# Attention outputs and state sums on halves of TensorE's columns

**Trace summary.** The page is one execution under the profiler, slowest core; times in us unless marked ns, Lnnn a source line. Parts: engine busy times, 40 slices in busy tenths (PEclk is TensorE's granted clock), DMA queues, the critical chain, the costliest instruction groups (busy, mean ns, idle before and its releaser), DMA issues.

```text
span 980.3 us, 13041 instructions
## 1 busy us (share of the span) xinstructions
PE 946.6 (97%) x5050; PEld 815.9 (83%) x5050; DVE 448.1 (46%) x732; ACT 302.8 (31%) x561; POOL 354.8 (36%) x322
## 2 busy tenths in 40 slices
PE   7888999899999999999999999999999999999998
PEld 6877999889988888888888888888888888888886
DVE  4566546656555554455532444333333333333332
ACT  2323222222322232232224543233233332332322
POOL 5234333323223232222324764434334334343332
PEclk8777999999999999999999999999999999999999
DMA  5721113111311111112011320010010010100101
GB/s 162 212 46 33 33 34 63 35 33 33 65 33 33 33 33 33 33 37 49 13 65 32 97 66 1 1 33 1 1 33 1 0 33 1 33 1 1 32 1 33
DMA packets 21101, 37.02 MB, mean 38 GB/s; under 512 B 2160, under 2 KB 14448, under 8 KB 21040
## 3 DMA queue, kind: packets, MB, share of 16 engines
q1 hardware_dynamic: 21040, 36.19, 15.7%
HBM read 31.47 MB, written 4.72 MB: 37 GB/s over the span
## 4 chain that ended last, share of the span: by engine, by line
issue 43%; PE 32%; POOL 20%; DVE 3%; DMA 1%; SPq 0%; ACT 0%; POOLq 0%; DVEq 0%; ACTq 0%
POOL g_lo L303 16%; PE h_ps L670 4%; PE y_ps L670 4%; PE y_ps L672 4%; PE y_ps L671 4%; PE h_ps L672 4%; PE h_ps L671 4%; PE a_ps L640 2%; POOL x_lo L310 2%; POOL w_lo L283 2%; PE a_ps L616 1%; PE a_ps L636 1%; PE a_ps L628 1%; DVE prod L467 1%; DVE inv L474 1%
## 5 line engine op out<-in xcount | busy, mean ns | idle before, releaser
L303 POOL TENSOR_TENSOR g_lo<-g,g_hi 128x512 fp32r<-128x512 f32 (+2 forms) x208 | 251.7, 1210 | 507.5 <-ACT g_hi L391 503.9
L384 ACT ACTIVATE g<-h_ps 128x512 f32<-128x512 f32 (+2 forms) x208 | 117.6, 565 | 493.9 <-PE h_ps L672 475.4
L670 PE MATMUL y_ps<-g_lo,w_hi 128*128 128x512 f32 (+2 forms) x624 | 234.4, 376 | 8.9 <-POOL g_lo L303 8.8
L670 PE MATMUL h_ps<-x_lo,w_hi 128*128 128x512 f32 (+2 forms) x624 | 240.9, 386 | 0.1
L672 PE MATMUL h_ps<-x_hi,w_lo 128*128 128x512 f32 (+2 forms) x624 | 234.2, 375 | 0.0
L671 PE MATMUL h_ps<-x_hi,w_hi 128*128 128x512 f32 (+2 forms) x624 | 233.9, 375 | 0.0
L672 PE MATMUL y_ps<-g_hi,w_lo 128*128 128x512 f32 (+2 forms) x624 | 233.3, 374 | 0.0
L671 PE MATMUL y_ps<-g_hi,w_hi 128*128 128x512 f32 (+2 forms) x624 | 233.3, 374 | 0.0
L531 DVE SCALAR_TENSOR_TENSOR g<-g 128x512 f32<-128x512 f32 x96 | 66.4, 692 | 248.7 <-ACT g L384 248.7
L670 PEld LDWEIGHTS y_ps<-g_lo,w_hi 128*128 128x128 f32 x624 | 118.2, 189 | 30.8 <-POOL g_lo L303 6.5
L524 DVE SCALAR_TENSOR_TENSOR g<-g,slopes,h_ps 128x512 f32<-128x512 f32 (+2 forms) x112 | 74.8, 669 | 142.9 <-ACT g L384 142.3
(11 more groups left out here) (69 smaller groups left out, 565.7 us busy)
## 6 DMA issues: line engine op xcount, KB each, us to landing
qka_sb<-qka SPq DMA_DIRECT2D x44, 288.0 KB, 4.8
y_all<-w SPq DMA_DIRECT2D x16, 384.0 KB, 6.4
qka_sb<-w SPq DMA_DIRECT2D x16, 384.0 KB, 3.1
v_sb<-v SPq DMA_DIRECT2D x24, 192.0 KB, 5.1
y<-y_all SPq DMA_DIRECT2D x18, 256.0 KB, 2.4
qka_sb<-qka SPq DMA_DIRECT2D x4, 192.0 KB, 4.2
qka_sb<-qka SPq DMA_DIRECT2D x4, 96.0 KB, 3.0
slopes<-slopes_in SPq DMA_DIRECT2D x1, 8.0 KB, 4.8
```

The costliest lines, as they stand in the source:

```text
L303: nc.gpsimd.tensor_tensor(g_lo[:, s % G_RING, 0:w_], g32[:, s % G32_RING, 0:w_], g_hi[:, s % G_RING, 0:w_].bitcast(F32), ALU.subtract).the ...
L384: nc.scalar.activation(g32[:, s % G32_RING, 0:w_], h_ps[s % 2][:, 0:w_], ACT.Relu, scale=-1.0 if first else 0.5, bias=0.0 if first else 0. ...
L670: nc.tensor.matmul(out_, wh, lo, start=start, stop=False)
```

**Timings so far.**

- median of 3 runs: 977.68 us (975.34 to 981.53)
- the profiled execution's own time: 981.99 us
- its span: 980.3 us
- mean granted TensorE clock: 0.977 of full speed
- PE (TensorE matmul) busy: 946.6 us, 97%
- PEld (weight load) busy: 815.9 us, 83%
- DVE (VectorE) busy: 448.1 us, 46%
- POOL (GpSimd) busy: 354.8 us, 36%
- ACT (ScalarE) busy: 302.8 us, 31%

**Reference program.**

```python
# q, k, v, alpha: (4, 8, 768, 48), float32
for t in range(S):
    state = alpha[:, :, t, :, None] * state + np.einsum('bhd,bhe->bhde', k[:, :, t], v[:, :, t])
    y[:, :, t] = np.einsum('bhd,bhde->bhe', q[:, :, t], state)
x = y.transpose(0, 2, 1, 3).reshape(3072, 384)
h = x @ w_in                                   # 384 -> 2048
x = (np.maximum(h, 0.0) + alpha * np.minimum(h, 0.0)) @ w_out
h = x @ w2_in
g = np.where(h >= 1, h, np.where(h <= -1, 0.0, (h + 1) ** 2 / 4))
out = g @ w2_out
```

**Modification.** In "mix", the outputs of 128 tokens are computed as two matmuls of 64 tokens each: the weights are 64 columns of q or of the masked scores, and the result goes to partitions 0 to 63 or 64 to 127 of the bank. The state sums of a pair, before one matmul with 112 weight columns and 96 moving ones, become one per head, with 48 weight columns and 48 moving ones, written to partitions 0 to 47 or 64 to 111. These per-head sums are the blocks that the state update reads; the blocks of one head's keys with the other's values are no longer computed. Waits and increments are the same.

```diff
+HALF = 64
...
                     for h in range(PAIRS):
-                        last = nc.tensor.matmul(scores_bank(u, 1)[0:ROWS, 2 * HD * h:2 * HD * (h + 1)], k_tok[:, h],
-                                                v_of(u)[:, 2 * HD * h:2 * HD * (h + 1)], start=True, stop=True)
+                        for e in range(2):
+                            r, c = slice(ODD * e, ODD * e + HD), slice((2 * h + e) * HD, (2 * h + e + 1) * HD)
+                            last = nc.tensor.matmul(scores_bank(u, 1)[r, c], k_tok[:, h, r], v_of(u)[:, c], start=True, stop=True)
                     last.then_inc(state_summed, 1)
                 fresh = u % CHUNKS == 0
                 if not fresh:
                     pe.wait_ge(state_done, 2 * states_before(u))
+
+                halves = [slice(HALF * i, HALF * (i + 1)) for i in range(2)]
                 for h in range(PAIRS):
                     if not fresh:
-                        nc.tensor.matmul(scores_bank(u, 0)[:, 2 * HD * h:2 * HD * (h + 1)], qka[0:ROWS, 0, h],
-                                         state[0:ROWS, h], start=True, stop=False)
+                        for t in halves:
+                            nc.tensor.matmul(scores_bank(u, 0)[t, 2 * HD * h:2 * HD * (h + 1)], qka[0:ROWS, 0, h, t],
+                                             state[0:ROWS, h], start=True, stop=False)
                     for e in range(2):
                         c = slice((2 * h + e) * HD, (2 * h + e + 1) * HD)
-                        last = nc.tensor.matmul(scores_bank(u, 0)[:, c], att[:, e, h], v_of(u)[:, c], start=fresh,
-                                                stop=fresh or e == 1)
+                        for t in halves:
+                            last = nc.tensor.matmul(scores_bank(u, 0)[t, c], att[:, e, h, t], v_of(u)[:, c], start=fresh,
+                                                    stop=fresh or e == 1)
                 last.then_inc(outputs_done, 1)
```

**Estimate beforehand.** The prediction took TensorE, busy 97% of the span, as the bound: 1.34 us less per mix stage times 24 is 32 us, minus 5 us for changes into and out of the halved array, leaves 27 us: 950 us, range 932 to 988.

**Outcome.** Faster: a run takes 3.2% less time than it did.

The changed kernel takes 946.39 us (median of 4 runs, 945.83 to 946.68); the kernel before, in the same comparison, 976.51 us. The ratio is 0.9684, with a 95% interval from 0.9644 to 0.9724: 30.1 us less. The profiled execution has a span of 944.1 us at a mean granted clock of 0.989.

The account below looks back on a forecast made before the run.

Parts of the forecast that it names:

- The pace of the stage: In the mix stage, 3.39 us: paced by loading weights, in proportion to weight columns (112 against 128), not by moving columns.
- The overlap factor: In mix, column halves overlap like the row halves of the scores stage, factor 0.63: stage 2.05 us, 1.34 us less.
- The cost of changing into the halved array: At mix borders: 0.1 us for each change into and out of the halved array, an estimate, 5 us in all.
- All 24 units alike: Mix of every attention unit: the 1.34 us saved in the full-clock unit shown, times 24, gives 32 us.
- On the path that sets the end: TensorE has nothing to wait for around mix, so all 32 us saved lie on the path that sets the end.
- The other side: In mix: 69 ns is a floor per load and matmul, 1.0 us more per stage, 1002 us; slower by over 1% 0.17.

**Why the prediction was right.**

It said 950 us, faster, and 946.39 us was measured, where the kernel before took 976.51 us.

**The main cause.** The changed stage ("mix", the state sums and outputs of an attention unit) was paced by loading weights: about 108 ns for the 128 weight columns of each float32 matmul of its outputs, and not by the 48 or 96 columns that move. Cut into column halves that alternate, the load of one half goes on beside the other half's load and matmul, and twice the number of matmuls take less time: 0.40 us for the outputs of a pair of heads in place of 0.67 us, 2.10 us for a full stage in place of 3.39 us. That it is the overlap, and not the smaller size, is shown by the same matmuls in another order. With neighbours in the same half the stage took 3.60 us and the launch 980.19 us, against 946.39 us with alternating halves.

**The pace of the stage.** The prediction read the old stage as paced by weight loads because the starts lay about as far apart with 48 as with 96 moving columns. This was right. Had the 48 moving columns set the pace, the starts would have been some 20 to 40 ns apart (0.43 ns a column, or 0.83 ns, by the two readings of the run with 384 moving columns). The Trainium skill, "TensorE: Matmul & The Clock Gate", section "LDWEIGHTS (loading the stationary operand)", says that a load goes by its columns, at 1.2 per ns. By that, 128 columns take 107 ns and this case's trace agrees with 108 ns a matmul in a mix without state (1.73 us for 16); 64 columns take 53 ns, and with neighbours in the same half 56 ns were measured (1.80 us for 32).

**The overlap factor.** The prediction borrowed 0.63 from the scores stage, which alternates between halves of the rows (69 ns against 109), and came to 34 ns for an output matmul, 26 ns for a state sum and 2.05 us for a stage. Measured: 35 ns (1.70 us for 48), 25 ns and 2.10 us. The sizes are right, but in part by luck. The 69 ns are a mean over a short run with slow ends: its first and its last step are 0.21 and 0.20 us long. Between them the scores matmuls of the kernel before start in pairs, 7 ns apart, with a pair every 112 ns, so that the factor inside the run is 0.5. In the changed stage, too, eight output matmuls take 0.22 us, 27 ns each, half of the 55 ns within one half. What brings the mean back up are the state matmuls: with 96 moving columns they take 45 ns each, against the 55 ns by weight columns that the prediction had started from. So the factor was 0.5 with 48 moving columns and 0.8 with 96, and the mean of the two came out near the 0.63.

**The cost of changing into the halved array.** The prediction put it at 0.1 us for each way, 5 us in all, a figure that no row had given. Measured are 0.09 us on the way in (0.32 us instead of 0.23 us from the last dense matmul to the first of the stage) and 0.02 us on the way back (0.34 us instead of 0.32 us between the first two dense matmuls behind it). That is 2.5 us for the 22 stages between the dense steps, so the term was about twice too large.

**All 24 units alike.** This was coarse. Of the 22 units between the dense steps, 15 saved 1.29 us, four without state sums 0.87 us, and three without a state 1.07 us: 26.1 us where 22 x 1.34 is 29.5 us. That error and the one above have opposite signs and cancel: 27 us were predicted, and 23.7 us in these 22 units and 2.5 us in the first two were measured.

**On the path that sets the end.** The prediction said that TensorE waited for nothing there and the sum would arrive whole. It did: the engine's waits for its two main sources are 12.6 and 7.9 us where they were 12.7 and 8.8 us, and with the change in units 2 to 23 alone 23.3 us (20.4 to 26.2) of the 23.7 us showed in the timed runs.

**What it left out.** The clock. The first two units run ahead of the dense block, with the clock at its lower level (granted 0.50) after a wait of 4.7 us. Their two stages took 11.3 us in the profile before and 4.7 us after, and the first dense product started 8.1 us earlier. But with the change in these two units alone the launch gained only 2.5 us (1.3 to 3.9). How long the clock stays low differs from run to run, so the 36.2 us between the two profiled spans overstates the change. The timed 30.1 us hold some of it too: runs of the two kernels with the same granted clock, 0.987, have spans of 971 and 945 us, 26 us apart. That is the predicted 27 us. The time came out below the predicted 950 us by the other 4 us, which went with the clock and which the prediction didn't have.

**The other side.** The prediction feared that 69 ns in the scores stage was a floor for any pair of load and matmul, and then 1002 us. Matmuls that start 25 and 27 ns apart on the mean in the changed kernel rule that floor out. The Trainium skill, "TensorEngine Tiling (Array Packing)", section "Key Properties", says that tiles can load and run matmuls in parallel. For loads the runs here agree: a pair of output matmuls, one in each half, takes the 55 ns that one takes when its half runs alone. For the moving columns no run decides. With 384 moving columns in alternating halves each matmul took 165 ns and the launch 1050.27 us; that fits halves that move their columns one after another at 0.43 ns a column, and as well halves that move them at once at 0.83 ns. The 82 to 99 ns that 96 moving columns take in a half that runs alone speak for the second.

**What to carry to other kernels.**

Where float32 matmuls with few moving columns follow one another, look at the distance between starts: if it goes with the weight columns and not with the moving ones, the loads set the pace. Then it pays to cut the weights into two column halves that alternate in program order, at twice the number of instructions: here the outputs of a pair of heads went from 0.67 to 0.40 us. The alternation is what pays; the same halves in two long runs cost more than full width (3.60 against 3.39 us). A pair of halved matmuls with 48 moving columns took about 55 ns, with 96 about 90 ns and with 384 about 320 ns, where one full-width matmul with 48 or 96 took 109 ns. By 0.83 ns a column the gain would end at some 130 moving columns, an estimate from these numbers; whether more columns lose anything was not run, since no full-width float32 matmul with as many was timed.

Compare profiles only with a look at the granted clock: of the 36 us between the two profiled spans here, about 10 went with it.

**What the runs showed of the hardware that was not expected.**

- Column halves that alternate run at the pace that each has alone: the outputs of a pair of heads take 0.40 us for six instructions in one half, and 0.40 us for twelve in both. A matmul takes 27 ns on the mean with 48 moving columns, 45 ns with 96, 165 ns with 384.
- Matmuls of different column halves can start out of program order: with neighbours in the same half, a state matmul of the first half started at 276.76 us and three state sums of the second half, which stand before it in the program, in a group from 276.80 us on.
- Within one half, 96 moving columns made a matmul take 90 ns on the mean and 48 made it 55 ns. With 0.83 ns a moving column both come out: 80 ns of columns are longer than the load of 64 weight columns (about 55 ns), 40 ns are not. Whether a float32 column costs that at full width too wasn't tried.
- The 16 scores matmuls, in alternating halves of the rows, overlap in the same way: pairs 7 ns apart, one pair every 112 ns, with a step of 0.2 us at each end.
